# Attention and two MLPs on one core: up projections by seven block products over pairs of token tiles, the MLPs in sequence

**Profiler page.** One profiled execution on the slowest core, in us unless ns is written; L12 is line 12 of the kernel. 1 busy time (PEld: TensorE's weight loads), 2 busy tenths in 40 slices (PEclk: granted clock), 3 DMA queues, 4 the chain that ended last, 5 costly groups with the idle time before them and its releaser, 6 DMA issues.

```text
span 2194.7 us, 29614 instructions
## 1 busy us (share of the span) xinstructions
PE 2179.6 (99%) x9836; PEld 1826.6 (83%) x9836; DVE 1252.9 (57%) x1875; ACT 1018.1 (46%) x1722; POOL 3.2 (0%) x10
## 2 busy tenths in 40 slices
PE   8999999999999999999999999999999999999998
PEld 7888888888888888888888888888888888888887
DVE  6765555555565555656655555555555555555544
ACT  5554444444444454444544444444444444444443
POOL 0000000000000000000000000000000000000000
PEclk9999999999999999999999999999999999999999
DMA  8310001100011000112111010110110101101001
GB/s 294 96 49 20 19 19 25 33 19 19 19 29 29 19 19 20 33 23 49 37 20 19 1 20 0 19 19 0 19 18 1 19 0 19 19 0 18 10 1 19
DMA packets 215874, 60.94 MB, mean 28 GB/s; under 512 B 199281, under 2 KB 203377, under 8 KB 215825
## 3 DMA queue, kind: packets, MB, share of 16 engines
q1 hardware_dynamic: 215824, 60.31, 11.7%
HBM read 47.84 MB, written 12.45 MB: 27 GB/s over the span
## 4 chain that ended last, share of the span: by engine, by line
PE 99%; DVE 0%; DMA 0%; ACT 0%; issue 0%; DVEq 0%; SPq 0%
PE bank L321 32%; PE bank L323 32%; PE bank L322 32%; PE bank L455 2%; PE bank L402 0%; DMA qk<-in_k 0%; PE bank L416 0%; DVE s_acc L818 0%; PE bank L410 0%; DVE stats L822 0%; DVE rawl L713 0%; DVE out_sb L726 0%; ACT s_acc L592 0%; ACT rawh L521 0%; DVEq L90 0%
## 5 line engine op out<-in xcount | busy, mean ns | idle before, releaser
L747 DVE TENSOR_TENSOR g_sb<-r_sb 128x512 f32<-128x512 f32 (+1 forms) x768 | 527.3, 687 | 896.6 <-ACT r_sb L545 890.4
L545 ACT ACTIVATE r_sb<-bank 128x512 f32<-128x512 f32 (+1 forms) x768 | 456.0, 594 | 1109.3 <-PE bank L323 1102.1
L713 DVE TENSOR_TENSOR gl<-g_sb,gh 128x512 fp32r<-128x512 f32 (+1 forms) x768 | 519.7, 680 | 0.5 <-DVE g_sb L747 0.5
L533 ACT ACTIVATE gh<-r_sb 128x512 fp32r<-128x512 f32 (+1 forms) x768 | 470.7, 619 | 0.0
L321 PE MATMUL bank<-yh,w2h 128*128 128x512 f32 (+1 forms) x768 | 297.8, 388 | 0.0
L321 PE MATMUL bank<-xh,w1h 128*128 128x512 f32 (+1 forms) x768 | 297.4, 387 | 0.0
L322 PE MATMUL bank<-yl,w2h 128*128 128x512 f32 (+1 forms) x768 | 297.4, 387 | 0.0
L322 PE MATMUL bank<-xl,w1h 128*128 128x512 f32 (+1 forms) x768 | 297.4, 387 | 0.0
L321 PE MATMUL bank<-gh,o2h 128*128 128x512 f32 (+1 forms) x768 | 297.3, 387 | 0.0
L323 PE MATMUL bank<-yh,w2l 128*128 128x512 f32 (+1 forms) x768 | 297.3, 387 | 0.0
L323 PE MATMUL bank<-gh,o2l 128*128 128x512 f32 (+1 forms) x768 | 297.3, 387 | 0.0
(11 more groups left out here) (101 smaller groups left out, 1623.8 us busy)
## 6 DMA issues: line engine op xcount, KB each, us to landing
v_sb<-in_v SPq DMA_DIRECT2D x88, 128.0 KB, 3.0
out<-out_sb SPq DMA_DIRECT2D x88, 128.0 KB, 2.5
raw<-in_q SPq DMA_DIRECT2D x22, 256.0 KB, 2.7
raw<-in_k SPq DMA_DIRECT2D x22, 256.0 KB, 3.0
qk<-in_q SPq DMA_DIRECT2D x10, 512.0 KB, 5.2
qk<-in_k SPq DMA_DIRECT2D x10, 512.0 KB, 6.3
w_early<-in_moe_w_in SPq DMA_DIRECT2D x4, 512.0 KB, 6.0
xT<-in_moe_w_out SPq DMA_DIRECT2D x4, 512.0 KB, 3.9
```

The costliest lines, as they stand in the source:

```text
L533: nc.scalar.activation(gh[:, f % SLOTS, 0:n], r_sb[:, f % 2, 0:n], ACT.Square).then_inc(gh_done, 1)
L545: nc.scalar.activation(r_sb[:, f % 2, 0:n], h_ps[f % SLOTS][:, 0:n], ACT.Relu)\
L713: return nc.vector.tensor_tensor(dst, x, as32(hi), ALU.subtract)
L747: nc.vector.tensor_tensor(g_sb[:, f % 2, 0:n], r, r, ALU.mult).then_inc(sq_done, 1)
```

**Old kernel.**

| | us |
|---|---|
| median of 3 runs (2196.02 to 2198.31) | 2197.58 |
| the profiled execution | 2196.81 |
| its span from first to last instruction | 2194.7 |
| PE busy in it | 2179.6 (99%) |
| DVE busy | 1252.9 (57%) |
| ACT busy | 1018.1 (46%) |

**Task.**

```python
def _attn_ref(q, k, v, tau):            # 2 batches of 6080 x 256
    qn = q / (np.linalg.norm(q, axis=1, keepdims=True) + 1e-06)
    kn = k / (np.linalg.norm(k, axis=1, keepdims=True) + 1e-06)
    s = kn.transpose(0, 2, 1) @ qn / tau          # 256 x 256 for each batch
    a = np.exp(s - s.max(-1, keepdims=True))
    a /= a.sum(-1, keepdims=True) + 1e-09
    return (v @ a).astype(np.float32)
# then twice, with w_in 256 x 2048 and w_out 2048 x 256:
    h = np.maximum(x @ w_in, 0.0)
    x = h * h @ w_out
```

**Modification.** The up projection of a pair of token tiles and a pair of hidden blocks is a 2x2 by 2x2 product of blocks: two halves of the 256 inputs, two hidden blocks of 128, two tiles of up to 512 tokens. Done directly it takes eight block products. The changed kernel takes seven, in Strassen's manner (Winograd's form), each still of three matmuls. The weight combinations S1 to S4 are formed once for each of 8 pairs of hidden blocks (`combine_w`), the token combinations T1 to T4 once for each pair of tiles (`subtract_t`), and the sums of the products in part in PSUM (p1, p6, p7 and p4 all accumulate into bank 0, `ps_a`) and in part on DVE (`add11`, `add12`, `add22`). Down projections are as before.

A unit is now one MLP on one pair of tiles: a batch has 6 (`PAIRS`), the last with tiles of 480 tokens (`LAST`). First all 12 units of the first MLP run, then the 12 of the second (`UNITS` = 24). y of the first MLP goes to DRAM (`y_mid`) and comes back. A unit has 8 periods (`QUADS`), one for each pair of hidden blocks, 192 in all. In period k, PE does the seven products of k (21 matmuls) and the down projections of k-1 (24). The second MLP's weights take the place of the first's at the turn, chunk by chunk, as do the second batch's folded ones (`w_chunk`, `o_chunk`). The second batch's logits and all folds are plain float32 matmuls now, and the logits stay in one bank over all 24 half tiles. They come between d11 and p6 (`beside`), logits in units 1 to 4 in periods 0, 1, 2, 4, 6, 7. There are no hardware loops. Stages of one batch are no longer tied to the other MLP.

```diff
+    y_mid = nc.dram_tensor("y_mid", [LAYER, P, 4, TILE], f32).ap()
...
+        ps_a, ps_b, ps_c, ps_t = bank[0], bank[1], bank[2], bank[7]
+        y_ps = {(d, t): bank[3 + 2 * t + d] for d in range(2) for t in range(2)}
...
+            def store_out(u, t):
+                sp.wait_ge(out_ready, 2 * (u - LAYER) + t + 1)
+                n = width(u)
+                for a, d, dst in blocked(outs, u, t):
+                    src = xf[a * SQ32:(a + 1) * SQ32, 4 + 2 * t + d, 0:n].rearrange("p (n c) -> p n c", c=SQ32)
                     sp.dma_start(dst, src).then_inc(out_stored, 16)
...
+            load_v(0, 0)
+            load_w(0)
+            load_w(1)
+            load_w(2)
+            load_v(0, 1)
+            for c in range(3, QUADS):
+                load_w(c)
+            for c in range(QUADS):
+                load_o(c)
+            for step in range(PERIODS + 1):
+                u, p = divmod(step, QUADS)
+                if step == QUADS:
+                    sp.wait_ge(fold_taken, QUADS)
+                    load_raw(0)
+                if raw_half(step) is not None and raw_half(step) + 1 < RAWS:
+                    load_raw(raw_half(step) + 1)
+                if p == 0 and u + 1 < LAYER:
+                    load_v(u + 1, 0)
+                if p == 1 and 0 < u <= LAYER:
+                    store_y(u - 1)
+                if p == 2 and u + 1 < LAYER:
+                    load_v(u + 1, 1)
+                if p == 2 and LAYER <= u + 1 < UNITS:
+                    load_y(u + 1)
+                if p == 2 and LAYER < u < UNITS:
+                    store_out(u - 1, 0)
+                    store_out(u - 1, 1)
...
-                wait(pe, relu_done, c - SLOTS + 1)
-                wh_, wl_, _, _ = weights[kind]
-                ah, al = inputs[kind]
-                for cb in range(CB):
-                    cols = slice(f * P, (f + 1) * P)
-                    mm = three(h_ps[f % SLOTS][:, 0:n], wh_[:, cb, cols], wl_[:, cb, cols],
-                               ah[:, cb, 0:n], al[:, cb, 0:n], cb == 0, cb == CB - 1)
-                mm.then_inc(up_done, 1)
...
-            def down(kind, c, f, n):
-                pe.wait_ge(gl_done, c + 1)
-                for db in range(CB):
-                    cols = slice(db * P, (db + 1) * P)
-                    mm = three(y_ps[db][:, 0:n], oh[:, f, cols], ol[:, f, cols],
-                               gh[:, f % SLOTS, 0:n], gl[:, f % SLOTS, 0:n], f == 0, f == NF - 1)
-                mm.then_inc(down_done, 1)
...
+            def product(m, ps, Q, first):
+                u, c = divmod(Q, QUADS)
+                n = width(u)
+                cols = slice(m * P, (m + 1) * P)
+                ah, al = xh[u % 2][:, m, 0:n], xl[u % 2][:, m, 0:n]
+                nc.tensor.matmul(ps[:, 0:n], wsh[:, c, cols], ah, start=first, stop=False, skip_group_check=not first)
+                nc.tensor.matmul(ps[:, 0:n], wsh[:, c, cols], al, start=False, stop=False, skip_group_check=not first)
+                return nc.tensor.matmul(ps[:, 0:n], wsl[:, c, cols], ah, start=False, stop=True,
+                                        skip_group_check=not first)
...
+            def p1(Q):
+                u, c = divmod(Q, QUADS)
+                wait(pe, c21_relu, Q)
+                if c == 0:
+                    pe.wait_ge(x_lo, len(PIECES) * (u + 1))
+                if u % PAIRS == 0 and u <= LAYER:
+                    pe.wait_ge(w_lo, (u // PAIRS) * QUADS + c + 1)
+                product(0, ps_a, Q, True).then_inc(p1_done, 1)
+            def p2(Q):
+                wait(pe, c11_added, Q)
+                product(1, ps_b, Q, True).then_inc(p2_done, 1)
+            def p6(Q):
+                pe.wait_ge(p1_copied, Q + 1)
+                product(5, ps_a, Q, False).then_inc(p6_done, 1)
...
+            def p7(Q):
+                pe.wait_ge(u_copied, Q + 1)
+                product(6, ps_a, Q, False).then_inc(p7_done, 1)
+            def p4(Q):
+                pe.wait_ge(v_copied, Q + 1)
+                product(3, ps_a, Q, False).then_inc(p4_done, 1)
+            def p3(Q):
+                pe.wait_ge(c22_added, Q + 1)
+                product(2, ps_c, Q, False).then_inc(p3_done, 1)
...
-            def raw_logits(m, np_):
-                pe.wait_ge(raw_lo, m + 1)
-                wait(pe, raw_added, m)
-                logits(s_ps, rawh[:, 1, :], rawl[:, 1, :], rawh[:, 0, :], rawl[:, 0, :], 2, np_)\
-                    .then_inc(raw_ready, 1)
...
+                        mm = nc.tensor.matmul(ps_t[:, ib * C:(ib + 1) * C], raw[0:np_, 1, cols],
+                                              raw[0:np_, 0, j * C:(j + 1) * C],
+                                              start=m == 0 and j == 0 and ib == 0, stop=m == RAWS - 1 and j == 1,
+                                              skip_group_check=True)
+                mm.then_inc(raw_used, 1)
...
+            def fold(j):
+                pe.wait_ge(w_loaded[c], 32 * (b + 1))
+                for ib in range(CB):
+                    for jb in range(CB):
+                        at = slice(jb * C + ib * P, jb * C + (ib + 1) * P)
+                        mm = nc.tensor.matmul(ps_t[:, ib * C:(ib + 1) * C], probs_t[:, at],
+                                              w_raw[:, c, jb * 2 * P:(jb + 1) * 2 * P], start=jb == 0, stop=jb == CB - 1)
+                mm.then_inc(fold_ready, 1)
+            def beside(k):
+                if raw_half(k) is not None:
+                    raw_logits(raw_half(k))
+                j = w_chunk(k)
+                if j is not None and j < 2 * QUADS:
+                    fold(j)
...
+            for k in range(PERIODS + 1):
+                up, dn = k < PERIODS, k > 0
+                if up:
+                    p1(k)
+                    p2(k)
+                if dn:
+                    d11(k - 1)
+                beside(k)
+                if up:
+                    p6(k)
+                    p5(k)
+                if dn:
+                    d22(k - 1)
+                if up:
+                    p7(k)
+                if dn:
+                    d21(k - 1)
+                    d12(k - 1, 0)
+                if up:
+                    p4(k)
+                if dn:
+                    d12(k - 1, 1)
+                if up:
+                    p3(k)
...
+            def relu21(Q):
+                n = width(Q // QUADS)
+                act.wait_ge(p4_done, Q + 1)
+                wait(act, g21_lo, Q)
+                nc.scalar.activation(g_sb[:, F21, 0:n], ps_a[:, 0:n], ACT.Relu).then_inc(c21_relu, 1)
...
+            for k in range(PERIODS + 1):
+                up, dn = k < PERIODS, k > 0
+                u, p = divmod(k, QUADS)
+                if dn:
+                    square21(k - 1)
+                if up:
+                    copy_p1(k)
+                if dn:
+                    high(k - 1, G21, F21, c21_sq, d21_done, g21_hi)
+                if p == 1 and u > 0:
+                    take_y(u - 1, 1)
+                if dn:
+                    high(k - 1, G12, F12, c12_sq, d12_done, g12_hi)
+                beside_early(k)
+                if up:
+                    copy_u(k)
+                    high(k, G11, F11, c11_sq, d11_done, g11_hi)
+                beside_mid(k)
+                if up:
+                    copy_v(k)
+                if p == 0 and u > 0:
+                    take_y(u - 1, 0)
+                beside_late(k)
+                if up:
+                    relu21(k)
+                    high(k, G22, F22, c22_sq, d22_done, g22_hi)
...
+            def add22(Q):
+                n = width(Q // QUADS)
+                dve.wait_ge(p5_done, Q + 1)
+                dve.wait_ge(v_copied, Q + 1)
+                dve.wait_ge(g11_lo, Q + 1)
+                nc.vector.tensor_tensor(g_sb[:, F22, 0:n], ps_c[:, 0:n], p_sb[:, 0:n], ALU.add).then_inc(c22_added, 1)
+            def square(Q, f, added, done):
+                n = width(Q // QUADS)
+                dve.wait_ge(added, Q + 1)
+                h = g_sb[:, f, 0:n]
+                nc.vector.scalar_tensor_tensor(out=h, in0=h, scalar=0.0, in1=h, op0=ALU.max, op1=ALU.mult)\
+                    .then_inc(done, 1)
...
+            for k in range(PERIODS + 1):
+                up, dn = k < PERIODS, k > 0
+                if dn:
+                    add12(k - 1)
+                    square(k - 1, F12, c12_added, c12_sq)
+                    g_low(k - 1, G22, F22, g22_hi, g22_lo)
+                if up:
+                    add11(k)
+                    square(k, F11, c11_added, c11_sq)
+                if dn:
+                    g_low(k - 1, G21, F21, g21_hi, g21_lo)
+                    g_low(k - 1, G12, F12, g12_hi, g12_lo)
+                beside_early(k)
+                if up:
+                    g_low(k, G11, F11, g11_hi, g11_lo)
+                beside_mid(k)
+                if up:
+                    add22(k)
+                    square(k, F22, c22_added, c22_sq)
+                beside_late(k)
```

(24 more changed lines are left out.)

981 lines of the change are left out of this document (436 added, 545 removed).

**Estimate beforehand.** PE's matmul stream was taken as the bound: products -129.4, overflows +5.6, logits +6.9, folds +2.9 and +12.1, start -1.6, first period +4.5, end +6.5 sum to -92.5 us, from 2196.81 to 2104.3; range 2091 to 2148.

**Effect.** Faster: a run takes 3.7% less time than it did.

| | before | after |
|---|---|---|
| median | 2197.31 us | 2117.34 us |
| lowest to highest of 4 | 2196.02 to 2198.31 | 2112.90 to 2117.99 |
| the profiled execution | 2196.81 | 2112.90 |
| its span | 2194.7 | 2111.1 |

After is 0.9632 of before, with a 95% interval of 0.9615 to 0.9649: 80 us less. The forecast was 2104.3, with a range of 2091 to 2148. The time is inside the range, 13 us above the forecast.

The account below looks back on a forecast made before the run.

Parts of the forecast that it names:

- pace at 480 columns: Start-to-start spacing of PE's matmuls of 480 columns, taken midway between 448 and 512 columns: 0.2147 us.
- hand-overs of 192 periods: Passing results between PE, ACT and DVE within each period: all arrive early, the relu tightest by 0.5 us; cost 0.
- (a): Second layer's weights, periods 3 to 6 of unit 12: DVE's backlog peaks near 1.8 us, costing +1.5 us.
- (b): Second batch's exponentials on ACT: a table load and two exp ahead of the relu end late, +0.7 us.
- (c): Half tiles of q and k: single-buffered `raw` loads late, 0.85 us in each of four units, +3.4 us.
- fold of the second batch: Second batch's fold as plain float32 matmuls on PE: 13.8 us for 10.9 before, +2.9 us.
- start of the stream: When PE's stream begins after the first attention, fold and splits: 67.2 us for 68.81 before, -1.6 us.
- first period: Period 0, without down projections to cover hand-overs: 10.9 us for 6.5 us of matmuls, +4.5 us.
- wait for d22 in the last period: In the last period, PE's down projection d22 waits for DVE: +0.9 us.
- from the last matmul to the end: Closing copies, transposes and 16 stores after PE's last matmul: 11.8 us for 6.2 before, +5.6 us.
- the first rival: Small gaps fail: ACT or DVE late by 0.25 us in each of 192 periods, 48 us, 2152 us; chance 0.15.
- the slower one: Relu behind another full instruction delays p1 over 0.5 us each period, slower than before; 2258 us at 0.8; chance 0.03.

Follow-up runs that it names:

- e8: The changed kernel with the second layer's output weights split five periods earlier: 2114.17 us.
- e10: The changed kernel with earlier half-tile sum, output-weight splits and x splits, and the second batch's weights loaded ahead of the v tile: 2105.28 us.
- e3: The changed kernel with the half tile's sum on DVE moved from the end of period 6 into its middle: 2110.63 us.
- e5: The changed kernel with two spare relus ahead of the real one in every period: 2222.61 us.
- e1: The changed kernel run again without any edit, for its own spread: 2115.39 us.
- e2: The changed kernel with 28 spare matmuls on PE between the fold of the first chunk and the stream: 2112.51 us.
- e4: The changed kernel with one spare relu ahead of the real one in every period: 2137.38 us.

**Why the prediction was right, and by what it missed.**

The time was predicted by PE's stream with the hand-overs costed at nothing, and both hold. The profiled execution of after took 8.6 us more than forecast. By the forecast's own steps:

| step | forecast, us | trace of after, us |
|---|---|---|
| pace at 512 columns | 0.2267 | 0.2267 |
| pace at 480 columns | 0.2147 | 0.2167, so 1440 x 0.0020 = +2.9 |
| hand-overs of 192 periods | 0 | 0 |
| (a) turn of the layers | 1.5 | 4.1 |
| (b) exponentials | 0.7 | 0.84 |
| (c) `raw`, four waits | 3.4 | 4.3 |
| fold of the second batch: a wait | 0 | 1.36 |
| start of the stream | 67.2 | 66.9 |
| first period | 4.5 | 4.5 |
| wait for d22 in the last period | 0.9 | 0.99 |
| from the last matmul to the end | 11.8 | 11.2 |

The stream took 2032.9 us for the 2023.2 that the forecast's sum implies, 9.7 more. The pace (2.9), the turn (2.6), the fold (1.4), `raw` (0.9) and waits of 0.7 near 138 us, in unit 0, make 8.5, (b) and d22 another 0.2. The remaining 1.0 isn't assigned.

**The pace at 480** was an interpolation midway between 448 and 512. In the last period of after, fifteen matmuls on the same pace:

```profile
2096.15 0.38 PE L344 MATMUL bank<-gl,oh 128*128 128x480 f32 x1
...
2099.40 0.38 PE L344 MATMUL bank<-gl,oh 128*128 128x480 f32 x1
```

3.25 / 15 = 0.2167. The cost falls by 0.0100 from 512 to 480 columns and by 0.0141 from 480 to 448: it is not a straight line, and the mid-point was a guess between two rows.

**The turn of the layers** (a) was mis-sized. I counted DVE's backlog once, at 1.8 us with a cushion of most of add22's margin. By the starts PE waits there in eight places of 0.2 to 0.7 us (the view of waits names five), spread over several periods, so the backlog is met more than once, and e8 gave the share of the output weights as 1.7 us.

**The fold of the second batch** was a missing term. `v_sb` is one buffer: the load of v waits until DVE has transposed the tile before out of it, and everything behind that load on SP waits too. DVE's transpose and SP's queue in after:

```profile
647.96 1.30 DVE L767 STREAM_TRANSPOSE xf<-v_sb 128x512 f32<-128x512 f32 x2
```

```profile
649.28 4.03 SPq L217 DMA_DIRECT2D v_sb<-in_v  x8
653.36 3.82 SPq L232 DMA_DIRECT2D w_raw<-in_moe_w_in  x6
```

The first of eight issues of v comes 0.02 us after the transpose, the eight take 4.03 us, and the weights wanted by the fold stand behind them. I had looked for this on the transposes, in another period, and had put the price into the range only. e10 moves the weights ahead, and the wait is gone.

**`raw`** (c): mechanism and places as predicted, units 1 to 4 in period 7, confirmed by e3. Each wait was 0.85 to 1.05 us for 0.85, and each costs 0.1 more, the slower first matmul behind a wait. That also belongs to (a) and to the fold.

**The exponentials** (b) came out by the row of before, and no drain stands behind the table load:

```profile
592.25 1.28 ACT L597 ACT_TABLE_LOAD   x1
593.55 0.51 ACT L597 ACTIVATE s_acc<-s_acc,stats 128x256 f32<-128x256 f32 x1
...
594.55 0.55 ACT L550 ACTIVATE g_sb<-bank 128x480 f32<-128x480 f32 x1
```

The exp starts 0.02 us after the load's end, so the drain of 1.38 us that the Trainium skill names (page "ScalarE: Activation LUTs", section "What ACT_TABLE_LOAD costs") is not seen; by it p1 would have waited some 2.1 us, and by the starts it waited 0.73.

**The hand-overs** came out at nothing, but nearer to the edge than I had worked out. The relu's margin is 0.39 us, not 0.5: I took 0.03 to 0.06 for handing on to another engine, and to a waiting PE it is 0.17. So the point from which the first rival and the slower one begin was right in kind and 0.1 us off in place. e5 is the slower case, made on purpose: the relu behind other full instructions, 2222.6 us. The price expected for e5, 0.44 to 0.54 us a period or +84 to +104, came out at +107.

**The rest of the 13 us** is that the median execution takes 4.4 us more than the profiled one. I had taken the distance of the profiled execution of before to its median (0.77) for what such a distance is. By the traces of after and e1 4.4 us of their difference of 4.7 arise by the stream's first two periods, and about 4.0 go with PE's slower pace; by e2 2.9 us are to be had by keeping PE busy. Why the slow pace lasts longer in one execution than in another, ahead of the stream too, was not settled.

**The range.** Its lower end of 2091 doesn't follow from what it names: without the overflows (5.6) and with the first period's loss at 2 (2.5 less) the sum is 2096.2. It takes an earlier start (up to 3.2) or a shorter end (up to 3.5) besides. The measured time lies 26 us above it, so nothing hangs on it here.

**What to carry to other kernels.**

Where one engine's stream is the bound, lay out one period by start times and give every hand-over its margin; here that held 192 times, and a delay costs nothing up to the margin and its full size times the number of periods beyond it, so the smallest margin is the number to know. For the one-off stages (start, turn, end), walk each queue in order, with every DMA issue counted (0.5 us each here), since the waits that this forecast missed all lay there. Measure a second execution's trace before taking the profiled one for the median.

**What the runs showed of the hardware that I had not expected.**

- After a matmul that had to wait the next one starts about 0.1 us later than otherwise (0.31 to 0.34 us for 0.227), also where the first seems to start in time (e4), and the view of waits doesn't count that.
- PE's clock after 7.2 us of idleness stayed at the lower level for 3.0 us of work in one execution (after) and 5.9 in another of the same program (e1). 191 waits of 0.31 us in e5 did not lower it: 1.00 from 100 us on.
- At the very start the matmuls ran at the spacing of the lower level (0.43 us for 0.22) to 8.3 us in after and to 10.8 us in e1, while the clock column said 1.00.
- 32 more columns do not cost the same everywhere: 0.0141 us from 448 to 480, 0.0100 from 480 to 512.
- Spare matmuls in an idle stretch of PE cost nothing and returned 2.9 us (e2).
